# Band values of attention loaded in 48 rows in place of 38, and a weight load moved behind a gather

### What is the reference?

```python
def _attn_ref(q, k, v):             # B 4, H 8, S 576, D 64
    q_d, k_d, v_d = means over groups of 4 positions of q, k, v
    out_d = sm_attn(q_d, k_d, v_d)  # softmax attention of the means, 144 x 144
    out_up = np.repeat(out_d, 4, axis=2)
    mask = np.abs(pos[:, None] - pos[None, :]) < 4
    ... scores where mask, softmax, attn
    out_local = np.matmul(attn, v)  # the band: each query sees 7 keys
    return out_up + out_local
def _moe_ref(x, w1, w2, w3, w_out): # x 2304 x 512, F 1024
    return ((x @ w1) * (x @ w2) @ w3) @ w_out
def _moe2_ref(x, w_gate, w1, w2):   # 8 experts, top 1
    for e in range(E):
        out[mask] = gate_w[mask, None] * (np.maximum(x[mask] @ w1[e], 0) @ w2[e])
```

### Which lines change?

The windows of band values are laid out with 48 positions in place of 38, and all 48 are loaded; the products still read the first 38. The buffer has 112 partitions in place of 102. Apart from that, the load of expert 1's first weights is issued behind the wait for expert 0's three gathers and behind the load of expert 1's list, in place of ahead of them.

```diff
+    KV = vwin.shape[2]
...
-    vw_b = [at(f"vw_b{b}", [KR, NH, 2, D2], F32, AT + 9344 + 5120 * b) for b in range(2)]
+    vw_b = [at(f"vw_b{b}", [QW + KV, NH, 2, D2], F32, AT + 9344 + 5120 * b) for b in range(2)]
...
                 for odd, n in ((0, NH), (1, NW // 2)):
-                    sp.dma_start(vw_b[b][QW * odd:QW * odd + KW, 0:n], vwin[i, odd, :, 0:n]).then_inc(s_vw[b], 16)
+                    sp.dma_start(vw_b[b][QW * odd:QW * odd + KV, 0:n], vwin[i, odd, :, 0:n]).then_inc(s_vw[b], 16)
...
             load_first(EARLY_M, M3)
-            sp.wait_ge(s_e1, KD)
-            load_e1(1)
             for m in range(M3):
                 sp.wait_ge(s_xg[m], 16)
             load_entries(1, entry_g, s_eg)
+            sp.wait_ge(s_e1, KD)
+            load_e1(1)
             sp.wait_ge(s_e2, KFF)
             load_e2(1)
...
-    wide, half, rows = 64, 32, 32 + 2 * pad
+    wide, half, rows = 64, 32, 48
...
-                at[odd, :, j, x] = _np.minimum(wide * (at.shape[2] * odd + j) + half * x, S + 2 * pad - rows) + _np.arange(rows)
+                first = wide * (at.shape[2] * odd + j) + half * x
+                at[odd, :, j, x] = _np.minimum(first + _np.arange(rows), S + 2 * pad - 1)
```

### What did one profiled run look like?

The page is one execution under the profiler, slowest core; times in us unless marked ns, Lnnn a source line. Parts: engine busy times, 40 slices in busy tenths (PEclk is TensorE's granted clock), DMA queues, the critical chain, the costliest instruction groups (busy, mean ns, idle before and its releaser), DMA issues.

```text
span 776.0 us, 16224 instructions
## 1 busy us (share of the span) xinstructions
PE 707.6 (91%) x6093; PEld 633.7 (82%) x6094; DVE 411.9 (53%) x945; ACT 268.3 (35%) x600; POOL 174.1 (22%) x191
## 2 busy tenths in 40 slices
PE   4898989864899999999999999797999999999993
PEld 3686767753898999989989899695898999899892
DVE  5587555544321673755737657651473675375350
ACT  4354444334112221221212222241463655455330
POOL 5475565421200001010010000401403113203101
PEclk9899798985899999999999999989999999999997
DMA  9554444351301002002010070104554775565300
GB/s 289 144 183 154 146 151 152 130 168 56 118 0 41 1 1 41 0 0 41 0 41 0 0 258 1 54 15 146 182 170 142 243 251 174 172 231 174 136 20 26
DMA packets 44185, 82.53 MB, mean 106 GB/s; under 512 B 10382, under 2 KB 18576, under 8 KB 44016
## 3 DMA queue, kind: packets, MB, share of 16 engines
q1 hardware_dynamic: 39648, 70.79, 28.2%
q0 software_dynamic: 4496, 11.18, 4.4%
HBM read 72.35 MB, written 11.18 MB: 108 GB/s over the span
## 4 chain that ended last, share of the span: by engine, by line
PE 73%; DMA 14%; DVE 4%; POOL 3%; SPq 2%; issue 2%; ACT 1%; POOLq 0%; DVEq 0%
PE ps L825 26%; PE ps L898 15%; PE ps L906 13%; PE ps L832 11%; DMA v_b<-in_v 6%; DMA vw_b<-in_vwin 5%; PE ps L698 3%; SPq L347 2%; DVE w_s L1281 2%; PE ps L890 1%; DMA xg<-x_rows,entry_g 1%; PE ps L758 1%; DMA expert_lists<-entry,slot 1%; DMA entry_g<-expert_lists 1%; POOL expert_lists L607 1%
## 5 line engine op out<-in xcount | busy, mean ns | idle before, releaser
L825 PE MATMUL ps<-x_s,w_s 128*128 128x384 f32 x1152 | 202.5, 336 | 0.8 <-DVE x_s L1281 0.8
L825 PEld LDWEIGHTS ps<-x_s,w_s 128*128 128x128 f32 x1152 | 201.5, 189 | 1.6 <-issue 1.2
L898 PE MATMUL ps<-x_s,w_s 128*128 128x256 f32 (+3 forms) x864 | 122.1, 302 | 2.0 <-DVE w_s L1281 1.1
L898 PEld LDWEIGHTS ps<-x_s,w_s 128*128 128x128 f32 x864 | 120.5, 192 | 3.2 <-issue 1.5
L906 PE MATMUL ps<-w_s,h_s 128*128 128x512 f32 x504 | 117.7, 393 | 0.0
L906 PEld LDWEIGHTS ps<-w_s,h_s 128*128 128x128 f32 x504 | 94.7, 189 | 19.3
L832 PE MATMUL ps<-w3o_s,h_s 128*128 128x512 f32 x432 | 102.2, 395 | 0.0
L832 PEld LDWEIGHTS ps<-w3o_s,h_s 128*128 128x128 f32 x432 | 81.2, 190 | 16.6
L1420 DVE CUSTOM_DVE_ANT_0 junk<-x_sb,wg 128x512 f32<-128x512 f32 x128 | 88.2, 689 | 4.1 <-DVE logits L1420 1.3
L1413 DVE TENSOR_TENSOR p_sb<-a_sb,ps 128x384 f32<-128x384 f32 x48 | 26.6, 554 | 119.1 <-ACT a_sb L1142 116.8
L607 POOL DMA_INDIRECT expert_lists<-entry,slot x18 | 20.6, 1143 | 293.1 <-DVE slot L1456 289.4
(11 more groups left out here) (138 smaller groups left out, 716.9 us busy)
## 6 DMA issues: line engine op xcount, KB each, us to landing
e_raw<-in_ew SPq DMA_DIRECT2D x16, 2048.0 KB, 8.5
qk_b<-in_qk SPq DMA_DIRECT2D x16, 582.0 KB, 13.7
v_b<-in_v SPq DMA_DIRECT2D x16, 288.0 KB
x_rows<-x_sb SPq DMA_DIRECT2D x18, 256.0 KB, 4.4
w_r<-in_w3t SPq DMA_DIRECT2D x16, 256.0 KB, 11.9
vw_b<-in_vwin SPq DMA_DIRECT2D x16, 190.0 KB
vw_b<-in_vwin SPq DMA_DIRECT2D x16, 152.0 KB
w_r<-in_wo SPq DMA_DIRECT2D x8, 256.0 KB, 5.6
```

The costliest lines, as they stand in the source:

```text
L825: mm = nc.tensor.matmul(ps[:, 2 * (f % 2) + w, 0:C], w_s[:, s, col:col + P], x_s[:, r, k, :], start=(k == 0 and n == 0), stop=(k == KD - 1 ...
L898: mm = nc.tensor.matmul(ps[:, f % 2, 0:width], w_s[:, s, k * FF + f * P:k * FF + (f + 1) * P], x_s[:, r, k, c0:c0 + width], start=(k == 0 ...
```

### How fast was the old version?

| what | value |
|---|---|
| median of 3 runs | 776.38 us |
| profiled execution, its own time | 777.73 us |
| its span | 776.0 us |
| TensorE matmul busy | 707.6 us (91%) |
| VectorE busy | 411.9 us (53%) |
| DMA in the chain that ended last | 14% |
| last start of a product with the band values (L758) | 192.4 us |
| TensorE busy, clock, 40 to 57 us | 17.00 of 17.00 us, 1.00 |
| TensorE busy, clock, 57 to 108 us | 45.23 of 51.00 us, 0.87 |
| TensorE busy, clock, 108 to 160 us | 43.08 of 52.00 us, 0.87 |
| TensorE busy, clock, 160 to 197 us | 20.68 of 37.00 us, 0.64 |
| VectorE busy in the same stretches | 14.98, 33.63, 28.73, 15.96 us |
| load of `vw_b`, per pair | 190 KB and 152 KB |
| other loads per pair: `qk_b`, `v_b` | 582 KB, 288 KB |
| pieces of w3 and w1 | 256 KB each |
| expert 1's first cast of weights (ScalarE) | starts at 555.54 us |

### What happened to the run time?

Faster: a run takes 4.9% less time than it did.

The kernel takes 738.36 us (median of 4 runs, 736.51 to 741.12) against 776.5 us before (4 runs, 776.36 to 776.83): the ratio is 0.951, with a 95% interval of 0.948 to 0.954. The profiled execution of the changed kernel took 738.22 us, its span is 736.5 us; the span before was 776.0 us.

What follows compares the result with a forecast made beforehand. The prediction took the attention stage to wait for loads, not for TensorE. From 776.4 us it took off 33 us there and 3 us for the late gather: 740 us, stated as 741, range 732 to 753 us.

Steps and rivals of the forecast that it cites:

- The cause that it named: Attention stage, loads of band values: 38 rows go to two of sixteen DMA engines, 48 rows to all sixteen, three each.
- share of other loads: Attention stage: besides 171 KB of band values, each of two engines moves an estimated 104 KB per pair, 275 KB in all.
- the gain in the attention stage: Attention stage, the 13 remaining pairs: 102 us in place of 135.5, a gain of 33 us.
- TensorE sets the pace again: Attention stage, with loads no longer limiting: nine pairs with folds at 7.9 to 8.1 us each, 72 us.
- the four pairs without folds: Attention stage: four pairs at 6 to 6.5 us each, with about 6 us of VectorE work in each.
- the 2 MB of w2: Attention stage: the load of w2 still cuts in and adds some 4 us to the 102 us.
- The move of the weight load: Late gather of expert 0: 6.61 us beside a 2 MB weight load, 3 us gained; weights still land before their cast.
- The way to a slower kernel: Attention stage: 48 rows on as few engines as 38 cost 1.8 us in each of 13 pairs, 797 us; slower 0.03.

### Why was the prediction right?

The prediction was 741 us in a range of 732 to 753, and the kernel took 738.4 us. The cause that it named is the one that the runs show. That the sum came out within 3 us is in part luck: one term was 6.7 us too small, one 3.9 us too large, and 3.0 us were gained in a stretch that it did not mention.

**The cause: 38 rows are carried by two of the sixteen DMA engines, 48 by sixteen.** Before the change the rate during the loads of band values stood at 48 to 67 GB/s, at its lowest an eighth of the 393 that the fastest 2 us reached, and TensorE, GpSimd and SyncE waited behind them; a pair took 10.9 us. That the divisors of the row count decide, and not its size, is shown by three kernels that differ in one number. With 48 rows the kernel took 738.4 us against 776.5 with 38. On a second chip, where the kernel with 38 rows took 778.3 us, 39 rows (3 times 13) took 740.1 us and 46 rows (2 times 23) 792.0 us. So one row more than 38 brought the gain, and eight more, at 46, made it slower by 1.8%. With 46 rows the plateaus at 50 to 55 GB/s were there again, and a pair took 12.5 us in place of 10.9; the 36 KB more on each of two engines account for 1.5 of these 1.6 us. The traces confirm the number of engines: as its data landed, a load of 38 or 46 rows added to its semaphore 2 times, one of 39 rows 13 times, and one of 48 rows 16 times. The prediction's share of other loads, 104 KB an engine, was an estimate and too high; the loads listed in the trace come to 76 KB. The Trainium skill, page "DMA: Bandwidth & Descriptors", section "Why a DMA increments its semaphore by 16 and not by 1", says that a load runs on the largest number of engines up to 16 that divides the slowest dimension of both its source and its destination. By that rule 38, 39, 46 and 48 rows go to 2, 13, 2 and 16 engines, and the counts and the four times agree. Between 13 and 16 engines no difference shows (ratios of 0.951 both).

**The size of the gain in the attention stage, forecast 33 us.** The dense stage began at 165.40 us in place of 197.58: 32.2 us earlier. Of these, 30.9 us are in the thirteen pairs that the forecast summed: they took 104.8 us (from 56.36 to 161.14) where 102 were forecast; before they took 135.7 us (from 55.57 to 191.23). The 48 rows alone made the kernel 35.0 us faster in its own comparison.

**The step that failed: "TensorE sets the pace again", nine pairs with folds at 7.9 to 8.1 us, 72 us.** A fold is the piece of w3 @ w_out that TensorE multiplies between the products of a pair. The nine pairs took 78.7 us: the first 7.92 us, the other eight 8.84 us each. TensorE was not the limit: VectorE was busy for 49.45 of 51 us between 57 and 108 us (33.63 before). I had costed VectorE only for the pairs without folds, and from its busy time before, about 6 us a pair; for the eight pairs with folds this was 6.3 us before and 8.6 us after. The time before was low because GpSimd mostly stood waiting for late loads when VectorE normalized, that is, multiplied the probabilities by the reciprocals of their sums. With the loads in time GpSimd works beside it, and most of these instructions take 1.7 to 2.0 us in place of 0.5 to 0.6. With part of GpSimd's additions left out, and VectorE, TensorE and the loads as they were, the pace went to 7.92 us and the kernel to 730.3 us. So about 0.9 us a pair of the gain that TensorE's pace would allow (8.84 less 7.92), 7 us over eight pairs, went into contention between these two engines. The Trainium skill, page "SBUF — State Buffer", section "Who interferes with whom", says that VectorE's two-input elementwise operations contend with GpSimd's reads when both inputs are in SBUF, and that a reduction (`tensor_reduce`) never contends on trn2. The trace agrees: the normalizations have both inputs in SBUF, and VectorE's sum over the same data took 495 to 505 ns in all of its 16 instances, 13 of which overlap GpSimd's work (one stands beside a GpSimd addition at 89.7 us).

**The term that was too large: the four pairs without folds, 24 to 26 us, and 4 us more for the 2 MB of w2, 30 us in the sum.** Together they took 26.1 us. These 3.9 us made up for more than half of the 6.7 us that the others took longer. Whether the pairs or the load of w2 had been costed too high, no run separates.

**The move of the weight load, forecast 3 us.** The late gather took 3.54 us in place of 6.61, since 2 MB of weights no longer ran beside it. The whole kernel agrees: the move alone, with 38 rows, made it 3.9 us faster (ratio 0.9948, 0.9928 to 0.9968), and the 48 rows without the move took 743.3 us, where both parts with 39 rows took 740.1 on the same chip. The weights were not late: they were issued at 501.65 us, behind the gather, and landed at 509.47, and their cast followed directly on the casts of the tokens at 516.2 us.

**The way to a slower kernel, 797 us if 48 rows also went to few engines,** did not come about for 48 rows. It did for 46 rows: 792.0 us.

### What carries over to other kernels?

When a load is slow, look at the rate while it runs alone: a plateau at a simple fraction of the full rate points to few DMA engines, and a few rows of padding, chosen so that the row count has a large divisor up to 16, can be worth more than the bytes they cost. Here one row more, 39 in place of 38, brought as much as ten. A slow load hides contention: the busy time of an engine, read while its neighbour waits for data, is a lower bound for the stage once the data comes in time. A bulk load that nobody needs yet belongs behind a small one that is in the chain.

### What did the hardware show that I had not expected?

- A row count of 46 cost 52 us against 39, on the same bytes per row: a pair took 12.5 us.
- SyncE itself was held up by the loads on few engines. The issues of band values on its queue took as long as 5.7 us before and at most 0.5 us after; with 46 rows it was again 5.6 us, with 39 rows 0.5 us (min/median/max in ns, first before, then after):

```profile
L347 SPq DMA_DIRECT2D vw_b<-in_vwin x32: 233/1290/5734, 9.0 to 171.7; - x32
```
```profile
L348 SPq DMA_DIRECT2D vw_b<-in_vwin x32: 310/334/500, 9.6 to 152.3; - x32
```

- VectorE's normalization of 342 values took 0.52 us alone and up to 1.98 us beside GpSimd. An operation on nine values, the addition of 1e-9 to the sums, took 0.17 us alone and up to 1.31 us beside GpSimd; at 90.24 us it ended within 0.02 us of GpSimd's addition. This small operation is 2% of the chain that ended last.
- TensorE stood idle for about 4 us ahead of the early gather's tokens (3.83 us before, 4.10 us after) and then worked without a break. Its granted clock was 0.50 behind that, the lower of its two levels (1.2 GHz), and it came back to 2.4 GHz at different times. The windows behind the gather (busy times, then the clock, DMA share and GB/s), before and after:

```profile
503.10:505.00 1.90, 1.88 (x7) 1.69 (x8) 0.80 (x2) 0.93 (x2) 0.00 (x0) 0.50 0.00 0
...
509.00:511.00 2.00, 2.00 (x11) 2.00 (x11) 0.00 (x0) 0.00 (x0) 0.00 (x0) 0.50 0.05 10
511.00:513.00 2.00, 2.00 (x16) 2.00 (x15) 0.42 (x1) 1.49 (x3) 0.00 (x0) 0.83 0.02 4
```
```profile
471.50:473.40 1.90, 1.89 (x7) 1.69 (x8) 0.80 (x2) 1.00 (x2) 0.00 (x0) 0.50 0.00 0
473.40:475.40 2.00, 2.00 (x15) 1.82 (x14) 0.69 (x2) 0.58 (x1) 0.00 (x0) 0.99 0.01 4
```

  Before, the clock stayed low for 8 us; after, for 2 us. The stretch from the early gather to the last lists took 18.8 and 15.7 us, 3.0 us of the measured gain that I had not forecast. In the 9 us behind the gather, the mean clock was 0.86 to 0.88 in four profiled executions with the moved load (after, the move alone, 39 rows, 46 rows), and 0.52 in the two without it (before, 48 rows alone). But in the profiled execution of the kernel with less work on GpSimd (742.7 us), which has the moved load too, it was 0.50 (459 to 468 us), and the stretch comes ahead of the moved load in time. So no link to the move is shown, and what brings the clock back early stays open.
